# Cutting GpSimd's low-part subtractions into pieces of 256 columns in a Strassen-style float32 kernel

## What was changed

A helper `low_parts` cuts a subtraction along its columns into instructions of 256 columns, and the three subtractions of the weights' low parts go through it: 3, 4 and 4 instructions in place of one each. The semaphore is raised by the last piece. The waits in front and the order of the work stay as they are. `differences` is not touched.

```
+PIECE = 256
...
+            def low_parts(low, whole, high):
+
+                n = low.shape[1]
+                for at in range(0, n, PIECE):
+                    c = slice(at, min(at + PIECE, n))
+                    last = nc.gpsimd.tensor_tensor(low[:, c], whole[:, c], high[:, c], ALU.subtract)
+                return last
...
             def first_low(u):
                 r = raw1[:, u % 2].rearrange("p k c -> p (k c)")
                 pool.wait_ge(b_hi, u + 1)
-                nc.gpsimd.tensor_tensor(w1l[:, u % 2, B22:T1, :].rearrange("p m c -> p (m c)"), r[:, KW:4 * KW],
-                                        w1h[:, u % 2, B22:T1, :].rearrange("p m c -> p (m c)").bitcast(F32),
-                                        ALU.subtract).then_inc(b_lo, 1)
+                low_parts(w1l[:, u % 2, B22:T1, :].rearrange("p m c -> p (m c)"), r[:, KW:4 * KW],
+                          w1h[:, u % 2, B22:T1, :].rearrange("p m c -> p (m c)").bitcast(F32)).then_inc(b_lo, 1)
                 pool.wait_ge(t_hi, u + 1)
...
+                low_parts(w1l[:, u % 2, T1:, :].rearrange("p m c -> p (m c)"),
+                          tt[:, :, :].rearrange("p m c -> p (m c)"),
+                          w1h[:, u % 2, T1:, :].rearrange("p m c -> p (m c)").bitcast(F32)).then_inc(t_lo, 1)
 
             def second_low(u):
                 pool.wait_ge(w2_hi, u + 1)
...
+                low_parts(w2l[:, u % 2].rearrange("p i d -> p (i d)"), raw2[:, u % 2].rearrange("p i d -> p (i d)"),
+                          w2h[:, u % 2].rearrange("p i d -> p (i d)").bitcast(F32)).then_inc(w2_lo, 1)
```

## The program it belongs to

```
attention: kv = k^T v per head (no softmax); o = q kv; x = o / rms(o) * g_norm     4 x 8 heads, 576 rows, 64 wide
           x is laid out as 2304 tokens x 512
MLP:       h = x @ w_in (512 x 2048); h = max(h,0) + alpha*min(h,0); x2 = h @ w_out (2048 x 512)
experts:   P = 8 rounds of row and column normalising of exp(x2 @ w_gate - max)
           out = sum over 8 experts e of P[:, e] * (max(x2 @ w1[e], 0) @ w2[e])     w1[e] 512 x 1024, w2[e] 1024 x 512
```

## The kernel as it stood

| | |
|---|---|
| median of 3 runs | 2110.5 us |
| the profiled execution | 2112.4 us, of which the span of the program's instructions is 2110.5 us |
| busy: TensorE matmuls | 2015.2 us (95%) |
| busy: VectorE | 1030.1 us (49%) |
| busy: ScalarE | 834.1 us (40%) |
| busy: GpSimd | 1229.0 us (58%) |
| GpSimd's L371, L375, L382 | 222.2 + 292.3 + 291.7 us, 120 of each |
| chain that ended last | TensorE 84%, VectorE 11%, ScalarE 2%, issue 2% of the span |
| DMA | 69 GB/s mean |

### Its profile

One profiled execution on the slowest core, in us unless ns is written; L12 is line 12 of the kernel. 1 busy time (PEld: TensorE's weight loads), 2 busy tenths in 40 slices (PEclk: granted clock), 3 DMA queues, 4 the chain that ended last, 5 costly groups with the idle time before them and its releaser, 6 DMA issues.

```text
span 2110.5 us, 25714 instructions
## 1 busy us (share of the span) xinstructions
PE 2015.2 (95%) x10204; PEld 1805.3 (86%) x10204; DVE 1030.1 (49%) x1413; ACT 834.1 (40%) x1390; POOL 1229.0 (58%) x858
## 2 busy tenths in 40 slices
PE   7888899899799999999999999999999999999999
PEld 7777788688698988899889898898888888898898
DVE  4756766766737543343463344443345443343443
ACT  5633333333344334334344334334344334334342
POOL 3245545455456666666666666666666666666663
PEclk9899999899899999999999999999999999999999
DMA  9412111121122121221222222222212221222221
GB/s 227 113 40 61 42 58 60 41 60 60 41 60 61 60 80 61 67 73 61 78 64 88 61 80 61 71 70 60 80 61 90 62 79 61 73 67 60 80 61 40
DMA packets 174983, 146.41 MB, mean 69 GB/s; under 512 B 9728, under 2 KB 141840, under 8 KB 174864
## 3 DMA queue, kind: packets, MB, share of 16 engines
q1 hardware_dynamic: 174144, 144.74, 23.3%
q10 hardware_dynamic: 720, 0.03, 0.0%
HBM read 140.01 MB, written 4.72 MB: 69 GB/s over the span
## 4 chain that ended last, share of the span: by engine, by line
PE 84%; DVE 11%; ACT 2%; issue 2%; DMA 0%; ACTq 0%
PE ps L895 14%; PE ps L894 14%; PE ps L893 14%; PE ps L870 13%; PE ps L872 13%; PE ps L873 12%; DVE neg L619 3%; DVE cb L622 3%; DVE xc L612 2%; DVE cb L638 1%; ACT hh L480 1%; PE ps L794 1%; PE ps L804 1%; DVE hh L630 1%; PE ps L909 1%
## 5 line engine op out<-in xcount | busy, mean ns | idle before, releaser
L870 PE MATMUL ps<-xc,w1h 128*128 128x384 f32 x1680 | 574.0, 342 | 70.6 <-DVE cb L622 39.1
L895 PE MATMUL ps<-w2h,hh 128*128 128x512 f32 x1440 | 576.7, 400 | 0.0
L894 PE MATMUL ps<-w2l,hh 128*128 128x512 f32 x1440 | 574.3, 399 | 0.0
L872 PE MATMUL ps<-xc,w1h 128*128 128x384 f32 x1680 | 571.9, 340 | 0.0
L873 PE MATMUL ps<-xc,w1l 128*128 128x384 f32 x1680 | 567.9, 338 | 0.0
L893 PE MATMUL ps<-w2h,hh 128*128 128x512 f32 x1440 | 566.1, 393 | 0.0
L371 POOL TENSOR_TENSOR w1l<-raw,w1h 128x768 fp32r<-128x768 f32 x120 | 222.2, 1852 | 516.8 <-ACT w1h L461 516.8
L375 POOL TENSOR_TENSOR w1l<-tt,w1h 128x1024 fp32r<-128x1024 f32 x120 | 292.3, 2436 | 257.5 <-ACT w1h L467 257.4
L870 PEld LDWEIGHTS ps<-xc,w1h 128*128 128x128 f32 x1680 | 320.6, 191 | 112.1 <-DVE cb L622 36.6
L632 DVE SCALAR_TENSOR_TENSOR hh<-cb,hh 128x384 fp32r<-128x384 f32 x288 | 284.3, 987 | 173.5 <-ACT hh L486 173.5
L872 PEld LDWEIGHTS ps<-xc,w1h 128*128 128x128 f32 x1680 | 320.9, 191 | 32.8
(11 more groups left out here) (94 smaller groups left out, 1782.4 us busy)
## 6 DMA issues: line engine op xcount, KB each, us to landing
raw<-in_moe_w SPq DMA_DIRECT2D x384, 256.0 KB, 3.5
raw<-in_moe_w_in SPq DMA_DIRECT2D x48, 256.0 KB, 4.0
raw<-in_moe_w_out SPq DMA_DIRECT2D x48, 256.0 KB, 3.0
qkv<-in_q SPq DMA_DIRECT2D x16, 288.0 KB, 6.5
qkv<-in_k SPq DMA_DIRECT2D x16, 288.0 KB, 7.0
qkv<-in_v SPq DMA_DIRECT2D x16, 288.0 KB, 7.8
out<-acc SPq DMA_DIRECT2D x12, 192.0 KB, 2.5
out<-acc SPq DMA_DIRECT2D x12, 128.0 KB, 2.4
```

Of the source, the lines that this page charges most:

```text
L870: nc.tensor.matmul(bank, wh, xh, start=i in (M1, M2, M5) and kt == 0, stop=False, skip_group_check=True)
L872: nc.tensor.matmul(bank, wh, xl, start=False, stop=False, skip_group_check=True)
L894: nc.tensor.matmul(ps[:, t, :], hi, wl, start=False, stop=False)
L895: last = nc.tensor.matmul(ps[:, t, :], lo, wh, start=False, stop=closes_sum(u) and i == 1)
```

## A guess before measuring

TensorE bounds the kernel, busy 2015.2 of 2110.5 us, idling for VectorE, which waits out GpSimd's whole instructions. Gains of 11.2 + 6 + 3 + 1.3 = 21.5 us off the 2110.5 median gave 2089 us (2070 to 2103).

## On the chip

New time over old: 0.9874, so faster.

The changed kernel takes **2084.4 us** (2083.8 to 2085.1), against 2111.2 for the kernel before, four runs of each: ratio 0.9874, 95% interval 0.9857 to 0.9891, 26.7 us less. The forecast was 2089 (2070 to 2103), that is 21.5 us less than the 2110.5 known then.

A forecast was written before the change was run, and what follows sets the result against it.

The forecast's parts named there:

- (b): MLP unit: six VectorE instructions between M7 and M2 each meet a fresh piece; 0.75 us lost; 2124 us; chance 0.07.
- (d): VectorE: lockout shifts from neg to other links without net gain, stage ends give 3 us or less; 2108 us; chance 0.05.
- The MLP unit: MLP stages: each unit 0.62 us shorter, contention 1.86 in place of 2.48 us; 18 units give 11.2 us.
- The four terms: Time over free in an MLP unit: neg 0.44, C22's cb 0.43, its low part 0.56, C12's cb 0.43; sum 1.86 us.
- The near tie: MLP unit: L361 issued at 305.20, low part L630 at 305.24; given to GpSimd, costing 0.56 us (0 to 0.6).
- rival (a): MLP unit: VectorE wins the near tie or phases fall well; unit gains 1.18 us; 2078 us; chance 0.27.
- The stage ends: Three MLP stage ends: M4 released 3.3 us sooner, about 1.3 lost up to M2; net 2.0 each, 6 us.
- the expert ends: Two expert stage ends: M4 free in time, M2 waits for low parts; 0 to 4.4 us each, taken 1.5; 3 us.
- the clock: Whole kernel: shorter idle times should bring fewer half-clock stretches; 1.3 us gained (0 to 6).
- L619's mean: Sign: mean time of neg (L619) falls from 1181 ns to under 700, none above 1.1 us.
- the factors' 1.5 us: Sign at stage ends: xc<-xtb and xc<-xta take about 1.5 us in place of 3.1.
- L630's 1.1 us: Sign: the hidden values' low part (L630), never slowed before, shows some of about 1.1 us.

## Looking back

### Why the prediction was right, and where not

**The mechanism** is shown: an instruction of VectorE waits for the end of GpSimd's running one, and the piece's length is the price (512, 256, 128 columns: 2106.8, 2084.4, 2062.1 us). It is not every instruction of VectorE. In the traces of before and after all 360 block sums, which read one input from PSUM, take 0.54 to 0.56 us, and neg and cb of C21, read from PSUM, 0.61 and 0.56; from 100 us on every held one reads SBUF alone. Rivals (b) and (d) fall with the time.

**The MLP unit.** The forecast was 0.62 us less a unit and 1.19 of idle left; measured are 17.72 - 17.05 = 0.67 and 1.11 to 1.14 (0.74 to 0.81 in three units). The four terms were 0.44, 0.43, 0.56 and 0.43 over free; measured 0.38, 0.42, 0.56 and 0.42. The near tie went to GpSimd, and did so in every ordinary unit: 23 of the 96 low parts on L635 take some 1.12 us, and one of them lies ahead of each of the 18 M2. It is no accident: behind a cb the pending piece runs 0.60 us and ScalarE's copy takes 0.59, while the next GpSimd instruction is issued 0.05 us before the piece ends. So rival (a)'s premise, that the offsets might fall either way, was wrong. 18 x 0.67 = 12.1 us against 11.2. The sum under rival (a) is off: 21 + 6 + 3 + 1.3 is 31 and not 33, which moves its 2078 to 2079 and nothing else.

**The stage ends.** From the last ordinary M2 to the M2 behind the stage's end, the kernel before took 27.08, 27.07 and 27.08 us, the one after 24.93, 24.93 and 25.11: 6.3 us against 6. Its two parts were both too small: M4 starts 4.0 us sooner after the last ordinary M2 where 3.3 were worked out, and 1.8 are lost again behind it where 1.3 were, so part of the agreement is luck. At the expert ends M4's wait went from 2.8 to 0.4 us and M2's from 0.3 to 1.8, as the text said (the second of them is the wait for the low part):

```profile
1060.82 0.41 PE L875 MATMUL ps<-xc,w1h 128*128 128x384 f32 x1 [0.38 <-DVE cb L643]
...
1063.93 0.51 PE L875 MATMUL ps<-xc,w1h 128*128 128x384 f32 x1 [1.83 <-DVE hh L637]
```

From the MLP's end to the M2 behind the first expert end is 3.7 us less, to the one behind the second 0.9 less, from there to the end 1.6 more: 3.0. That it is the number taken is luck, since it was put at 1.5 each inside a range of 0 to 4.4: from M4 to M2 each end is 2.5 us shorter, the way from the MLP's end to the first M4 is 1.2 us shorter, and that behind each expert end 1.6 longer. The last 1.6 is the clock: before, the stretch at half clock lay ahead of that M2, in VectorE's shadow; now it begins 0.6 us behind it, where TensorE alone sets the pace.

**A term that was left out.** The change touches the attention part too, since GpSimd makes the low parts of the first two units there. In the kernel before, VectorE's xs<-os,rinv was held beside a w1 low part up to 3.02 us, and TensorE stood 1.22 us behind it; with pieces none takes over 1.33 us, and that wait is gone (before, then after):

```profile
46.00 2.34 POOL L375 TENSOR_TENSOR w1l<-tt,w1h 128x1024 fp32r<-128x1024 f32 x1
46.13 3.02 DVE L576 TENSOR_TENSOR xs<-os,rinv 96x768 f32<-96x768 f32 x1
...
46.56 1.01 DVE L581 TENSOR_TENSOR xs<-os,rinv 96x768 f32<-96x768 f32 x1
```

TensorE's first M1 starts 1.3 us sooner (91.88 us against 93.14), of which 0.8 are left at unit 1's M2 (111.88 against 112.67). The prediction read TensorE's waits from 100 us on and put nothing on this part.

**The step that was mis-sized** is the clock, 1.3 us. The two profiled spans differ by 28.3 us; 12.1 + 6.3 + 3.0 and the 0.8 of the attention part leave 6.1 us. Most lies where the kernel before has more time at half clock. Three ordinary units took 18.34 to 18.36 us, each with a stretch at half clock, and now take 17.05 with none, 0.6 us apiece beyond the unit's gain. The units that turn x2 in the third MLP stage (409.81 to 457.51 us before, 394.36 to 438.06 after) are 4.0 us shorter: their mean granted clock rose from 0.90 to 0.95, and TensorE's longest wait for acc fell from 1.73 to 0.67. Unit 1 gave 0.7 us beyond its share. Over the whole span the mean granted clock is 0.980 before and 0.986 after in the profiled executions. That the shorter idle times keep the clock up was argued, and not tested apart from them.

**Of the signs** named ahead, L619's mean, the factors' 1.5 us, L630's 1.1 us and GpSimd's rise came; cb stayed higher than the 0.8 us said (0.95), because nearly every such cb has a piece in front of it. TensorE's waits fell less than forecast (30.9 and 12.5 us, not 27 and 9), while the time fell more: behind a stage's end it stands up to 3.6 us where it stood 3.0, and still starts 2 us sooner. The sum of waits is not the time.

### What to carry to other kernels

Where an engine off the critical path shares something with the one on it, look at the length of its single instruction, not at its busy share: here 16% more GpSimd time bought 1.3%, and a finer cut with one added wait 3.0%. Count what follows behind a lockout too: at 256 columns a pending piece went first behind nearly every neg. And there is a smallest piece: too short, and it both makes the engine the bound and, issued back to back, shuts the other one out.

### What was not expected of the hardware

Pieces of 64 columns back to back (some 0.32 us each) held a neg up to 4.24 us across 15 pieces, and pieces of 128 columns (0.46 us) two low parts over 5.4 us; at 64 columns with a semaphore wait between the pieces no neg took over 0.59 us and no low part over 0.73. At 256 columns no VectorE instruction of these kinds was held over 0.7 us beyond its free time. And a GpSimd fill held neg (1.12 us for 0.42), but not an instruction with two SBUF inputs (0.56 us).
